# Two dense layers behind a windowed attention on one core: another order of loads, zeroing and bias work in the opening stage

### What does this kernel compute?

```python
scores = scale * q @ k.T                       # B=2, H=8, S=768, D=64
keep   = (pos_k < n_global) | ((0 <= rel) & (rel < n_local))   # 8 and 96
scores = where(keep, scores - slopes[h] * dist, -1e9)
x = softmax(scores) @ v                        # x: 1536 tokens x 512
g = s * relu(x @ w_in) ** 2 + b                # layer 1: 512 -> 2048 -> 512
x = g @ w_out
out = relu(x @ w_in2) ** 2 @ w_out2            # layer 2, same sizes
```

### What was edited?

SyncE issues the loads of six pairs, not four, ahead of the branch, with the values of pairs 2 and 3 between the q and k of the others. Behind the branch it issues lead pairs 6 to 16 with no weights between them, then pairs 17 to 19, each followed by one of weight chunks 0 to 2. Chunk 3 and pair 20 follow, and then chunks 4 to 7, which used to come ahead of pair 20. GpSimd computes the flag with fewer instructions and does four zeroings behind it; two of the four were ScalarE's. The bias of heads 6 and 7 is made by VectorE in place of GpSimd, and the 1 KB load of the gate goes from ScalarE's queue to SyncE's.

```diff
@@ -44,6 +44,7 @@
     LEAD = CT // P
     LED = LEAD * HP
     SP_PAIRS = FIRST_TILES * HP
+    POOL_HEADS = 6
 
     L2 = T // CT
     NOUT = T // CT
@@ -276,6 +277,7 @@
 
 
         PLACES = 2 * HP
+        AHEAD = HP + 2
 
         def place(n):
             return n % PLACES
@@ -347,20 +349,25 @@
 
             for n in range(HP):
                 load_led(n)
-            for n in range(2, HP):
+            load_led_values(2)
+            load_led(HP)
+            load_led_values(3)
+            load_led(HP + 1)
+            for n in range(HP, AHEAD):
                 load_led_values(n)
             cover = windows_cover(sp)
             with sp.If(cover):
-                for n in range(HP, LED + 1):
+                for n in range(AHEAD, LED + 1):
                     load_led(n)
                     load_led_values(n)
-                    if n > LED - HP:
-                        load_weights(0, 0, n - (LED - HP) - 1)
+                sp.dma_start(gate[:, 0:2], sb_in).then_inc(gate_loaded, 16)
                 for n in range(LED + 1, LED + HP):
-                    load_pair(n, n % 4, n < LED + HP + 1)
-                    load_weights(0, 1, n % 4 - 1)
-                load_weights(0, 1, 3)
+                    load_pair(n, n % 4, True)
+                    load_weights(0, 0, n - LED - 1)
+                load_weights(0, 0, 3)
                 load_pair(LED + HP, 0, True)
+                for j in range(4):
+                    load_weights(0, 1, j)
                 load_weights(0, 2, 0)
                 for j in range(1, 4):
                     load_pair(LED + HP + j, j, False)
@@ -373,10 +380,10 @@
                         load_pair(HP * tile + j, j, False)
             with sp.Else():
 
-                for n in range(HP):
+                for n in range(AHEAD):
                     sp.wait_ge(lead_loaded[n], 16)
                     sp.wait_ge(led_v_loaded[n], 16)
-                sp.wait_ge(pad_zeroed[2], 1)
+                sp.dma_start(gate[:, 0:2], sb_in).then_inc(gate_loaded, 16)
                 sp.wait_ge(scores_ready, 2)
                 for j in range(4):
                     load_weights(0, 0, j)
@@ -428,7 +435,7 @@
                 elif n < SP_PAIRS:
                     pe.wait_ge(pad_zeroed[2], n // 2 - 1)
                 else:
-                    pe.wait_ge(pad_zeroed[1], 3 if place(n) < HP else 4)
+                    pe.wait_ge(pad_zeroed[2], 3 if place(n) < HP else 4)
                 pe.wait_ge(lead_loaded[place(n)], 16 * (n // PLACES + 1))
 
                 wait(pe, scores_read, 2 * (n - 1))
@@ -723,10 +730,8 @@
             act.dma_start(ident[:], ident_in).then_inc(ident_loaded, 16)
             for n in range(2):
                 act.dma_start(led_values(n)[:, 0:VC // 2], v_in[n, :, 0:VC // 2]).then_inc(led_v_loaded[n], 16)
-            act.dma_start(gate[:, 0:2], sb_in).then_inc(gate_loaded, 16)
             for j in (2, 3):
                 nc.scalar.memzero(qk_raw[D:P, j, 0:QC + WIN]).then_inc(pad_zeroed[1], 1)
-            nc.scalar.memzero(qk_raw[D:P, :, QC + WIN:]).then_inc(pad_zeroed[1], 1)
 
             def raw_weights(f):
                 return w_raw[:, bass.ds(f, 1), :].rearrange("p o n -> p (o n)")
@@ -775,8 +780,6 @@
 
                 def copy_led(n):
                     copy_pt(n, n, t_bank[n % 2], 2 * P if n < SP_PAIRS else 4 * P)
-
-                nc.scalar.memzero(w_raw[D:P, 2 * HP:3 * HP, QC + WIN:QC + KCOL]).then_inc(pad_zeroed[1], 1)
 
                 def split_xk_hi(k, bank, columns):
                     return nc.scalar.copy(xt_part(x_hi, LEAD - 1)[:, k:k + columns],
@@ -978,6 +981,11 @@
                 vec.tensor_scalar(table_mask, table_mask, 1.0, -DROPPED / SCALE, ALU.subtract, ALU.mult
                                   ).then_inc(masks_ready, 1)
 
+            def window_bias(h):
+                dve.wait_ge(masks_ready, 1)
+                link(nc.vector.scalar_tensor_tensor(bias_all[:, h], table_dist, -slopes[h] / SCALE, table_mask,
+                                                    ALU.mult, ALU.add))
+
             def first_bias(j):
                 for h in (2 * j, 2 * j + 1):
                     made = nc.vector.scalar_tensor_tensor(bias_first[:, h], first_dist, -slopes[h] / SCALE, first_mask,
@@ -996,7 +1004,7 @@
                     normalise(n, n % HP, n // HP, v_bank[n % 2])
 
                 for n in range(LED + 1):
-                    if n >= SP_PAIRS and n < SP_PAIRS + HP:
+                    if n >= SP_PAIRS and n < SP_PAIRS + POOL_HEADS // 2:
 
                         dve.wait_ge(bias_ready, n - SP_PAIRS + 1)
                     negated_scores(n, n % HP, s_bank[n % 2], n < SP_PAIRS)
@@ -1008,6 +1016,8 @@
                         normalise_led(n - 4)
                     if n % HP == 0 and n > HP:
                         split_xt_lo(n // HP - 2, ps_h[:, 1])
+                    if n in (SP_PAIRS + 1, SP_PAIRS + 2):
+                        window_bias(n - SP_PAIRS - 1 + POOL_HEADS)
                     if n == LED - 1:
                         split_next(LEAD, 0)
                 normalise_led(LED - 3)
@@ -1165,9 +1175,9 @@
 
             def window_bias():
 
-                pool.wait_ge(pad_zeroed[2], 2)
+                pool.wait_ge(pad_zeroed[2], 4)
                 pool.wait_ge(masks_ready, 1)
-                for h in range(H):
+                for h in range(POOL_HEADS):
 
                     wait(pool, bias_ready, h // 2)
                     if h % 2:
@@ -1214,36 +1224,31 @@
                 nc.gpsimd.tensor_tensor(wout_lo[:, j % 2], raw[:, CT:], wout_hi[:, j % 2], ALU.subtract
                                         ).then_inc(wout_lo_done, 1)
 
-            def zero_places(j):
-
-                nc.gpsimd.memset(w_raw[D:P, 2 * HP + j:2 * HP + j + 2, 0:QC + WIN], 0.0).then_inc(pad_zeroed[2], 1)
-
-            def linked(instruction, count):
-
-                instruction.then_inc(flag_link, 1)
-                pool.wait_ge(flag_link, count)
+            def zero_places():
+
+                for j in (0, 2):
+                    nc.gpsimd.memset(w_raw[D:P, 2 * HP + j:2 * HP + j + 2, 0:QC + WIN], 0.0).then_inc(pad_zeroed[2], 1)
+                nc.gpsimd.memset(qk_raw[D:P, :, QC + WIN:], 0.0).then_inc(pad_zeroed[2], 1)
+                nc.gpsimd.memset(w_raw[D:P, 2 * HP:3 * HP, QC + WIN:QC + KCOL], 0.0).then_inc(pad_zeroed[2], 1)
 
             def compare_windows():
 
-                pool.wait_ge(pad_zeroed[2], 1)
                 pool.wait_ge(n_ready, 1)
                 n_global, n_local = n_val[:, 0:1], n_val[:, 1:2]
                 nc.gpsimd.tensor_scalar(in_window[:, 0:1], n_global, float(NGC), None, ALU.is_le)
                 nc.gpsimd.tensor_scalar(in_window[:, 1:2], n_local, 1.0, None, ALU.is_ge)
-                linked(nc.gpsimd.tensor_scalar(in_window[:, 2:3], n_local, PREV + 1.0, None, ALU.is_le), 1)
-                linked(nc.gpsimd.tensor_tensor(in_window[:, 3:4], in_window[:, 0:1], in_window[:, 1:2], ALU.mult), 2)
-                linked(nc.gpsimd.tensor_tensor(in_window[:, 0:1], in_window[:, 3:4], in_window[:, 2:3], ALU.mult), 3)
-                nc.gpsimd.tensor_copy(flag[:], in_window[:, 0:1]).then_inc(flag_ready, 1)
+                nc.gpsimd.tensor_scalar(in_window[:, 2:3], n_local, PREV + 1.0, None, ALU.is_le).then_inc(flag_link, 1)
+                pool.wait_ge(flag_link, 1)
+                nc.gpsimd.tensor_scalar(flag[:], in_window[:, 0:1], in_window[:, 1:2], in_window[:, 2:3],
+                                        ALU.mult, ALU.mult).then_inc(flag_ready, 1)
 
             nc.gpsimd.memset(zeros[:], 0.0).then_inc(zeros_ready, 1)
             window_iotas()
-            pool.wait_ge(iota_done, 3)
-            zero_places(0)
             compare_windows()
             cover = windows_cover(pool)
             with pool.If(cover):
                 pool.wait_ge(flag_ready, 1)
-                zero_places(2)
+                zero_places()
                 window_bias()
                 rounds_with_attention(pool, step)
             with pool.Else():
```

### What did one profiled run look like?

One profiled execution on the slowest core, in us unless ns is written; L12 is line 12 of the kernel. 1 busy time (PEld: TensorE's weight loads), 2 busy tenths in 40 slices (PEclk: granted clock), 3 DMA queues, 4 the chain that ended last, 5 costly groups with the idle time before them and its releaser, 6 DMA issues.

```text
span 636.6 us, 10333 instructions
## 1 busy us (share of the span) xinstructions
PE 624.9 (98%) x3085; PEld 523.5 (82%) x3085; DVE 306.8 (48%) x745; ACT 313.4 (49%) x566; POOL 308.5 (48%) x255
## 2 busy tenths in 40 slices
PE   8979999999999999999999999999999999999997
PEld 6878888888888888887888888888888888888886
DVE  7647766556787655654333343333232233333332
ACT  7645555555655555555444454444454444444443
POOL 6425555555375555534444444444444444444442
PEclk9979999999999999999999999999999999999999
DMA  6994444222222222002222210000010000100001
GB/s 157 256 259 144 134 135 140 81 76 66 67 67 68 75 75 59 0 34 78 91 97 99 100 37 0 1 0 0 1 67 0 1 0 0 66 0 0 0 0 66
DMA packets 20035, 41.38 MB, mean 65 GB/s; under 512 B 3040, under 2 KB 9312, under 8 KB 20000
## 3 DMA queue, kind: packets, MB, share of 16 engines
q1 hardware_dynamic: 19280, 40.75, 22.3%
q10 hardware_dynamic: 720, 0.20, 0.2%
HBM read 37.80 MB, written 3.15 MB: 64 GB/s over the span
## 4 chain that ended last, share of the span: by engine, by line
PE 95%; DMA 2%; DVE 1%; issue 0%; ACT 0%; SPq 0%; POOL 0%; DVEq 0%; POOLq 0%
PE ps_y L542 14%; PE ps_h L509 14%; PE ps_y L536 14%; PE ps_y L534 14%; PE ps_h L514 13%; PE ps_h L519 13%; PE ps_b L483 4%; PE ps_b L467 2%; DMA qk_raw<-qk_in 2%; PE ps_s L458 1%; PE ps_s L456 1%; PE ps_y L483 1%; PE ps_y L549 1%; PE ps_h L494 1%; PE ps_h L581 1%
## 5 line engine op out<-in xcount | busy, mean ns | idle before, releaser
L1214 POOL TENSOR_TENSOR wout_lo<-w_raw,wout_hi 128x512 fp32r<-128x512 f32 x96 | 125.0, 1302 | 194.6 <-ACT wout_hi L824 194.6
L1119 DVE TENSOR_SCALAR g_hi<-square,gate 128x512 fp32r<-128x512 f32 x96 | 69.2, 721 | 281.0 <-ACT square L858 281.0
L534 PE MATMUL ps_y<-g_hi,wout_hi 128*128 128x512 f32 x384 | 150.2, 391 | 0.0
L536 PE MATMUL ps_y<-g_hi,wout_lo 128*128 128x512 f32 x384 | 149.6, 390 | 0.0
L1208 POOL TENSOR_TENSOR win_lo<-w_raw,win_hi 128x512 fp32r<-128x512 f32 x96 | 125.3, 1305 | 16.0 <-ACT win_hi L736 11.4
L852 ACT ACTIVATE relu<-ps_h 128x512 f32<-128x512 f32 x96 | 57.5, 599 | 118.3 <-PE ps_h L519 117.0
L824 ACT CAST wout_hi<-w_raw 128x512 fp32r (+1 forms) x96 | 59.7, 622 | 109.4 <-PE ps_y L542 106.6
L542 PE MATMUL ps_y<-g_lo,wout_hi 128*128 128x512 f32 x384 | 106.4, 398 | 0.9 <-DVE g_lo L1126 0.9
L509 PE MATMUL ps_h<-x_hi,win_hi 128*128 128x512 f32 (+1 forms) x380 | 104.9, 398 | 0.0
L514 PE MATMUL ps_h<-x_lo,win_hi 128*128 128x512 f32 (+1 forms) x380 | 102.0, 390 | 0.0
L519 PE MATMUL ps_h<-x_hi,win_lo 128*128 128x512 f32 (+1 forms) x380 | 101.9, 390 | 0.0
(11 more groups left out here) (108 smaller groups left out, 490.7 us busy)
## 6 DMA issues: line engine op xcount, KB each, us to landing
w_raw<-w_in SPq DMA_DIRECT2D x32, 512.0 KB, 3.7
qk_raw<-qk_in SPq DMA_DIRECT2D x67, 192.0 KB, 3.3
values<-v_in SPq DMA_DIRECT2D x40, 132.0 KB, 2.1
out<-tables SPq DMA_DIRECT2D x8, 256.0 KB, 2.5
out<-work SPq DMA_DIRECT2D x4, 256.0 KB, 2.1
w_raw<-qk_in SPq DMA_DIRECT2D x4, 192.0 KB, 7.2
qk_raw<-qk_in SPq DMA_DIRECT2D x4, 128.0 KB, 3.6
w_raw<-qk_in SPq DMA_DIRECT2D x4, 128.0 KB, 2.7
```

The source lines that it names most:

```text
L534: nc.tensor.matmul(ps_y[:, k, 0:n], wout_hi[:, j % 2, k * P:(k + 1) * P], g, start=bank_read is not None, stop=False)
L536: nc.tensor.matmul(ps_y[:, k, 0:n], wout_lo[:, j % 2, k * P:(k + 1) * P], g, start=False, stop=False)
L1119: nc.vector.tensor_scalar(g_hi[:, j % 2, 0:size], squares, s_gate, b_gate, ALU.mult, ALU.add).then_inc(g_hi_done, 1)
L1214: nc.gpsimd.tensor_tensor(wout_lo[:, j % 2], raw[:, CT:], wout_hi[:, j % 2], ALU.subtract).then_inc(wout_lo_done, 1)
```

### What were the times without the change?

| | before |
|---|---|
| median of 3 runs | 637.08 us (635.7 to 638.01) |
| profiled execution, its time | 638.44 us |
| profiled execution, its span | 636.6 us |
| TensorE busy (PE) | 624.9 us, 98% |
| VectorE, ScalarE, GpSimd busy (DVE, ACT, POOL) | 306.8, 313.4, 308.5 us |
| chain that ended last, TensorE's share | 95% |
| the same, "DMA qk_raw<-qk_in" | 2% |

### Faster or slower?

New time over old: 0.9901, so faster.

The kernel after the change takes 630.59 us (median of 4 runs, 630.53 to 630.76). The ratio to the kernel before is 0.9901, with a 95% interval of 0.9883 to 0.9919. Its profiled execution took 630.53 us and spans 628.7 us. Beside the three executions of the kernel before there was a fourth, of 3590.73 us, which its median leaves out.

The account below looks back on a forecast made before the run. The prediction took pair 17's transfer to end the lead and TensorE to bound the kernel behind it. From 637.1 us it took 6.5 us for pair 16's earlier start and 3 us for the clock: 627.6 us, range 623.8 to 632.5 us.

Parts of the forecast that it names:

- pair 17's transfer ended the lead: End of the lead: q and k of pair 17 landed 12.01 us after issue, holding VectorE's split until 37.63 us.
- The price put on the four chunks: Queue ahead of pair 17: four weight chunks, 2 MB at 255 GB/s, said to be 8.2 us of the 12.
- pair 16 would follow at 31 to 32 us: VectorE in the lead: pair 16 to start at about 31 to 32 us, not 38.7, saving 6.5 us.
- roughly 1.7 us a pair: Lead with data at hand: the pace claimed for VectorE and TensorE, from which pair 16's start was forecast.
- lead pairs 12 to 16 should also come sooner: Load queue in the lead: these pairs shared it with weight chunks and should come sooner; no size given.
- VectorE's wait for GpSimd's last bias lay within the saving: Lead: the 2.04 us wait goes with the bias of heads 6 and 7, counted inside the 6.5 us.
- under 1 us: VectorE in the lead: what it was forecast to pay for making the bias of heads 6 and 7.
- The clock term of 3 us: TensorE at the lead's end: without the long idle stretch most of the clock loss goes, an estimated 3 us.
- TensorE idle between 40 and 50 us: Kernel before: idle TensorE said to be granted 0.67 of full speed, eight value products taking 1.98 against 0.84 us.
- the zeroing costs nothing: GpSimd behind the flag: zeroing ends at about 9.5 us, where its bias work began anyway.
- chunk 0 comes in time: Weight chunk 0, now behind pair 17, should land at about 29 us, before ScalarE needs it.
- the saving reaches the end whole: Behind the first 50 us: TensorE is the bound, its work untouched, so what the lead saves is kept whole.

### Why was the prediction right, and where its sum was off?

The main cause of the gain is the order of the loads behind the branch. Before, four weight chunks of 512 KB stood in the queue ahead of the q and k of pair 17, the last of which landed 12.01 us after its issue; VectorE, which works in program order, stood 3.64 us for them with pair 16 behind it; TensorE stood 3.27 us and then worked at half clock (1.2 of 2.4 GHz) for some 6 us: the granted clock was 0.50 from 40 to 46 us. With the new order of loads put alone into the kernel before, it took 632.01 us against 637.24 us, which is 5.2 us, of 6.5 us that the whole change gains. With the old order put back into the kernel after, all else as changed, it took 636.34 us, a ratio to before of 0.9991 (0.9971 to 1.0011).

The time, 630.59 us, lies in the forecast range of 623.8 to 632.5 us, but 3 us above the 627.6 us that were forecast. Point by point:

- That pair 17's transfer ended the lead held. It landed 3.2 us after its issue with the change, and VectorE's wait of 3.64 us is gone. It held in a sharper form than the prediction put it: with all loads left as they were and only VectorE's split of pair 17 moved behind pair 16, the kernel took 632.78 us. The bytes were hardly too late for their use; the wait stood in a bad place. The price put on the four chunks, 8.2 us of the 12, was too high, though it is no term of the sum: with the loads changed alone the same transfer still took 5.8 us, so 6.2 us went. The first chunk had landed at 25.5 us (18.14 + 7.4), before that transfer was issued, which was at 25.60 us and not at 24.05.
- That pair 16 would follow at 31 to 32 us, 6.5 us sooner, was the term that was mis-sized: it starts at 33.65 us, 5.03 us sooner. The step that failed is "roughly 1.7 us a pair". From pair 12 on TensorE sets the pace, at 2.2 us a pair and more (0.92 of scores, 0.44 of transposes, 0.84 of value products); 1.7 us holds only while the value products are those of the first eight pairs, at 0.40 us. Pair 12 starts on VectorE at 24.16 us; four pairs at 1.7 us would have come to 31.0 us, and they took 9.49 us. The trace of the kernel before already had the right pace: pairs 13, 14 and 15 start on VectorE at 28.23, 30.42 and 32.62 us, with data at hand.
- That lead pairs 12 to 16 should also come sooner for want of chunks in the queue did not count: with the loads changed alone, pair 15 started on VectorE at 32.62 us, exactly as before.
- That VectorE's wait for GpSimd's last bias lay within the saving held: of its 2.04 us, 1.30 us arrive at pair 11 and stay (23.75 to 22.45 us), and the kernel with the loads alone, which keeps the wait, is 1.4 us slower than the full change. Pair 10 starts no sooner than before (20.57 for 20.34 us), so the loads ahead of the branch, the shorter flag and the zeroing had gained nothing up to there. The two biases that VectorE now makes cost it 0.71 + 0.42 us, a little over the "under 1 us" forecast. Without the new order of loads it brings nothing measurable (636.34 us), even with the zeroing and the loads ahead of the branch as changed; that the time won is waited away at pair 17 is argued, not shown.
- The clock term of 3 us held: from pair 16 to the first dense work it took 11.49 us before and 8.76 us after, 2.73 us less. The forecast called TensorE idle between 40 and 50 us; it was busy for 9.89 us of these 10, behind its pause. That this is the clock, and not the data, is shown by a kernel in which pair 17 stays late and 10 matmuls of zeros keep TensorE at work in its pause: the same stretch takes 8.74 us, and the kernel 634.66 us, 2.4 us less than before. The Trainium skill, Advanced Engine Details and Errata, section Clock Domains, says that the array's clock is gated to 1.2 GHz when idle; the trace agrees, with value products of 1.98 us behind the pause of 3.27 us and of 0.84 us without it.
- That the zeroing costs nothing and chunk 0 comes in time held: GpSimd's bias work began at 9.54 us for 9.42, and ScalarE split chunk 0 with no wait at 32.95 us. But chunk 0 landed at about 32.2 us, not at 29, so 0.8 us were to spare.
- That the saving reaches the end whole held: behind the first dense work 586.4 us were left before and 586.3 us after.

The sum in the traces is 3.64 (pair 17) + 1.30 (bias) + 2.73 (clock) = 7.67 us of the 7.76 us by which the first dense work came sooner (50.17 - 42.41). The forecast had 9.5 us. Of the 3 us between 630.59 and 627.6 us, 1.5 are the start of pair 16 (6.5 for 5.03), 0.3 the clock (3 for 2.73), and the other 1.2 come of mixing two executions: the rows are of one that took 638.44 us, and what they promised was taken off the median of 637.08 us. That is also why the medians differ by 6.5 us and the traces by 7.76.

### What carries over to other kernels?

When an engine that works in program order stands for a transfer, look first at what stands behind that wait and what stands ahead of the transfer in its queue: either moving the wait (632.78 us) or moving the bulk loads (632.01 us) takes most of the gain of 6.5 us, and what was gained ahead of the wait did not show in the time until one of the two was done (636.34 against 637.24 us, within the noise). Price a pipeline's pace from the stage in question, by the busiest engine's work on one item there, not from earlier, lighter items. Take what a trace promises off the time of the execution that was traced. Count a pause of TensorE twice, once for its length and once for the half clock behind it, here 2.7 us for a pause of 3.3 us; with ten matmuls in it, which left 1.09 us idle, the clock stayed at 1.00.

### What did the runs show of the hardware that was not expected?

A longer program for TensorE lost time far behind the place that was changed. With 15 more matmuls in the lead, TensorE stood 2.42 us near 366 us, just behind the jump out of the branch, its clock fell to a mean of 0.83 over 10 us, and 4.3 us were lost; with 10 more, and five two-part matmuls taken out of a branch that does not run, the pause was gone. The Trainium skill, Runtime: NRT & Kernel Launch, section Instruction fetch mechanics, says that a taken branch whose target is not among the pages at hand waits for a fetch. The trace agrees in that the pause stands at the branch's target and has no releaser; that it was a fetch, and that the place of the code and not the number of matmuls (15 against 10) decides, is not shown. In four of the ten executions of that kernel the mean clock was 0.999 or 1.0, and they took 637.21 to 637.84 us, against 639.14 to 641.52 us for the other six at 0.994 to 0.997; so the loss was not the same in each.

Executions in which the wait for pair 17 ends the lead scatter: 634.13 to 639.92 us for the kernel before, 633.95 to 637.55 us with the matmuls of zeros and the code in place. Those without that wait hardly do: 630.53 to 630.76 us after, 631.8 to 632.18 us with the loads alone, 632.53 to 633.0 us with the split moved. That VectorE's wait ended at 35.39, 36.22, 37.58 and 37.63 us in four traces of such kernels suggests that the landing time varies and goes into the total; it was not tried apart. Part of the scatter goes with the clock: of 36 executions of the kernel before, the two shortest, 634.13 and 634.21 us, are the only ones whose mean granted clock was 1.0 or 0.999, and the others have 0.992 to 0.997. Part does not: with the ten matmuls of zeros eleven of twelve have 0.999 or 1.0 and still take 633.95 to 636.44 us.
